# Linear attention and two dense layers: another order in the head and the first tile's steps, and k and v of batches two to four in 128 rows

**Profile.** One profiled execution on the slowest core, in us unless ns is written; L12 is line 12 of the kernel. 1 busy time (PEld: TensorE's weight loads), 2 busy tenths in 40 slices (PEclk: granted clock), 3 DMA queues, 4 the chain that ended last, 5 costly groups with the idle time before them and its releaser, 6 DMA issues.

```text
span 863.7 us, 10853 instructions
## 1 busy us (share of the span) xinstructions
PE 844.2 (98%) x4320; PEld 700.6 (81%) x4320; DVE 578.7 (67%) x992; ACT 371.4 (43%) x619; POOL 18.1 (2%) x29
## 2 busy tenths in 40 slices
PE   7899999999999999999999999999999999999998
PEld 5678878888888889988888778897788888888886
DVE  6777756453555446433557878978978887888775
ACT  4645333232332234333445444655544454445442
POOL 4000000000000000000000000000000000000000
PEclk9999999999999999999999999999999999999999
DMA  9911211111111000012221000100000010001001
GB/s 265 322 41 41 52 27 40 41 41 34 34 35 34 14 13 13 13 46 95 94 96 61 1 1 0 50 1 1 25 1 0 1 49 1 0 1 49 1 0 50
DMA packets 62466, 36.35 MB, mean 42 GB/s; under 512 B 49360, under 2 KB 52688, under 8 KB 62416
## 3 DMA queue, kind: packets, MB, share of 16 engines
q1 hardware_dynamic: 58976, 34.02, 13.8%
q10 hardware_dynamic: 3440, 1.64, 0.8%
HBM read 30.93 MB, written 4.72 MB: 41 GB/s over the span
## 4 chain that ended last, share of the span: by engine, by line
PE 86%; DVE 7%; ACT 4%; issue 1%; DMA 1%; ACTq 0%
PE banks L884 40%; PE banks L900 22%; PE banks L919 20%; PE banks L865 2%; PE banks L846 2%; DVE t L764 1%; ACT t L529 1%; DVE g L787 1%; DMA k_raw<-in_k_dram 1%; PE banks L855 1%; DVE t L759 1%; ACT wout_hi L433 1%; ACT t L531 1%; DVE wout_lo L684 1%; DVE t L754 1%
## 5 line engine op out<-in xcount | busy, mean ns | idle before, releaser
L884 PE MATMUL banks<-xhi,win_hi 128*128 128x512 f32 (+1 forms) x640 | 242.6, 379 | 5.3 <-DVE win_lo L684 3.8
L884 PE MATMUL banks<-xhi,win_lo 128*128 128x512 f32 (+1 forms) x640 | 236.2, 369 | 0.0
L884 PE MATMUL banks<-xlo,win_hi 128*128 128x512 f32 (+1 forms) x640 | 236.1, 369 | 0.0
L919 PE MATMUL banks<-wout_hi,g 128*128 128x512 f32 x576 | 190.6, 390 | 4.7 <-DVE g L787 3.8
L900 PE MATMUL banks<-g,wout_hi 128*128 128x512 f32 (+1 forms) x640 | 182.9, 370 | 0.0
L884 PEld LDWEIGHTS banks<-xhi,win_hi 128*128 128x128 f32 x640 | 120.9, 189 | 27.7 <-issue 5.0
L660 DVE SCALAR_TENSOR_TENSOR g_raw<-g_raw,s_col 128x512 f32<-128x512 f32 (+1 forms) x80 | 55.8, 698 | 127.7 <-ACT g_raw L451 127.7
L884 PEld LDWEIGHTS banks<-xlo,win_hi 128*128 128x128 f32 x640 | 121.1, 189 | 21.8 <-issue 1.0
L884 PEld LDWEIGHTS banks<-xhi,win_lo 128*128 128x128 f32 x640 | 120.9, 189 | 20.6
L900 PEld LDWEIGHTS banks<-g,wout_hi 128*128 128x128 f32 x640 | 115.1, 189 | 20.1
L919 PEld LDWEIGHTS banks<-wout_hi,g 128*128 128x128 f32 x576 | 108.2, 188 | 28.5 <-DVE g L787 6.3
(11 more groups left out here) (77 smaller groups left out, 717.3 us busy)
## 6 DMA issues: line engine op xcount, KB each, us to landing
wout_raw<-in_moe_w_out_dram SPq DMA_DIRECT2D x8, 1024.0 KB, 7.0
win_raw<-in_moe_w_in_dram SPq DMA_DIRECT2D x7, 1024.0 KB, 6.7
out_dram<-xy SPq DMA_DIRECT2D x18, 256.0 KB, 2.6
kbuf<-in_k_dram SPq DMA_DIRECT2D x24, 144.0 KB, 3.1
g_flat<-in_v_dram SPq DMA_DIRECT2D x24, 144.0 KB, 3.2
g_flat<-in_v_dram SPq DMA_DIRECT2D x4, 288.0 KB, 8.6
qbuf<-in_q_dram SPq DMA_DIRECT2D x8, 112.0 KB, 3.4
qbuf<-in_q_dram SPq DMA_DIRECT2D x8, 96.0 KB, 2.5
```

The source lines that it names most:

```text
L884: last = nc.tensor.matmul(Hb[c % ring][:, 0:w], a[:, i, cols], m, start=(i == 0 and n == 0), stop=(i == KC - 1 and n == XPASS - 1))
L919: last = nc.tensor.matmul(Y[i][:, :], g[:, slot(c), a, rows], m[:, f, :], start=(f == 0 and n == 0), stop=(f == FC - 1 and n == XPASS - 1))
```

**Old kernel.**

- median of 3 runs: 867.39 us (866.69 to 869.55)
- the profiled execution: 865.46 us, span 863.7 us
- TensorE matmul busy: 844.2 us, 98%
- VectorE busy: 578.7 us, 67%
- ScalarE busy: 371.4 us, 43%
- GpSimd busy: 18.1 us, 2%
- DMA: 36.35 MB, 62466 packets, 49360 of them under 512 B

**Computes.**

```python
# q, k, v: (4, 8, 576, 64); x: (2304, 512); w_in: (512, 2048); w_out: (2048, 512)
q_s = exp(q - max(q, -1)); q_s /= sum(q_s, -1) + 1e-9      # over the 64 elements of a row
k_s = exp(k - max(k, 2));  k_s /= sum(k_s, 2) + 1e-9       # over the 576 tokens
kv = einsum('bhsd,bhse->bhde', k_s, v)                   # (64, 64) for each batch and head
x = q_s @ kv                                                # then (b, s, h*d) = (2304, 512)
h = x @ w_in1;  x = (s * relu(h)**2 + b) @ w_out1
h = x @ w_in2;  out = (h * tanh(softplus(h))) @ w_out2
```

**Patch.** Four things are edited. In the head the transfers of k are all issued by SyncE and those of q by ScalarE, two of v move to ScalarE's queue and the first half quarter of w_in to SyncE's; two idle matmuls instead of four run ahead of the transposes and a half-width one follows each of the first three; the products of the four units are interleaved in another order on all engines. The first quarter of w_out is loaded and split in two halves. In the steps, the halves of the weights of the first tile are made ahead of the gate's own split and one or two of them a step earlier, the low half of x is made at the front of its step, and in the second layer two kinds of low half are made one step later. The later units hold k and v as 128 rows of 4 tokens and a fifth block of the last 64 tokens; for k this block is written twice, so that all 128 rows hold data, and the product reads it once.

```diff
-WARM_UP = 4
+WARM_UP = 2
+    JK = S // P + 1
+    REST = S % P
...
-        FIRST_HI = {1: ('in', 1), 2: ('out', 1), 4: ('in', 2), 6: ('out', 2), 8: ('in', 3), 10: ('out', 3)}
-        FIRST_LO = {2: ('in', 1), 3: ('out', 1), 5: ('in', 2), 8: ('out', 2), 9: ('in', 3), 12: ('out', 3)}
+        FIRST_HI = {0: ('in', 1), 1: ('out', 0), 2: ('out', 1), 4: ('in', 2), 6: ('out', 2), 8: ('in', 3), 10: ('out', 3)}
+        FIRST_LO = {1: ('in', 1), 2: ('out', 0), 3: ('out', 1), 5: ('in', 2), 8: ('out', 2), 9: ('in', 3), 12: ('out', 3)}
-        LATE_PARTS = {0: ('out', 2), 3: ('in', 3), 6: ('out', 3)}
+        LATE_HI = {0: ('out', 2), 3: ('in', 3), 6: ('out', 3)}
+        LATE_LO = {1: ('out', 2), 4: ('in', 3), 7: ('out', 3)}
...
# SyncE
                 for h in range(PAIR):
-                    sp.dma_start(n.kh[:, h], k_u[n.u, :, h]).then_inc(k_in, 16)
+                    head = k[n.pos, PAIR * n.p + h]
+                    sp.dma_start(n.kh[:, h, 0:JK - 1, :],
+                                 head[0:S - REST, :].rearrange("(r j) d -> r j d", j=JK - 1)).then_inc(k_in, 16)
+                    sp.dma_start(n.kh[:, h, JK - 1, :],
+                                 head[S - REST:S, :].unsqueeze(0).to_broadcast([2, REST, D])).then_inc(k_in, 16)
...
-            for p in range(0, NP, 2):
-                load_q0(sp, Unit(0, p))
-            for p in range(0, NP, 2):
+            for p in range(NP):
                 load_k0(sp, Unit(0, p))
-            for p in range(NP):
-                load_v0(Unit(0, p))
+            for p in range(2, NP):
+                load_v0(sp, Unit(0, p))
+            half = win_cols(0, 'first')
+            sp.dma_start(win_raw[:, :, half], w_in_d[0][:, :, half]).then_inc(win_first, 16)
             load_win(0, 0)
...
-            load_wout(0, 0)
+            half = wout_rows(0, 'first')
+            sp.dma_start(wout_raw[:, half, :], w_out_d[0][:, half, :]).then_inc(wout_first, 16)
             load_q(Unit(1, 0))
             load_k(Unit(1, 0))
             load_win(0, 1)
+            load_wout(0, 0)
             load_wout(0, 1)
             load_v(Unit(1, 0))
...
# ScalarE
-            for p in range(NP - 1):
+            for p in range(NP):
                 q_exp(Unit(0, p))
-            k_exp0(Unit(0, 0))
-            q_exp(Unit(0, NP - 1))
-            k_exp0(Unit(0, 1))
-            k_back(Unit(0, 0))
-            k_exp0(Unit(0, 2))
-            k_exp0(Unit(0, 3))
-            k_back(Unit(0, 2))
-            win_hi_part(0, 'first')
-            for p in range(NP):
-                take_qT(Unit(0, p))
-                if p == NP - 1:
-                    x_hi(Unit(0, 0))
-            for p in range(1, NP):
-                x_hi(Unit(0, p))
+                k_exp0(Unit(0, p))
+            for p in range(2, NP):
+                k_back(Unit(0, p))
+            take_qT(Unit(0, 0))
+            take_qT(Unit(0, 1))
+            win_hi_part(0, 'first')
+            x_hi(Unit(0, 0))
+            take_qT(Unit(0, 2))
+            x_hi(Unit(0, 1))
+            take_qT(Unit(0, 3))
+            x_hi(Unit(0, 2))
+            x_hi(Unit(0, 3))
...
                 relu(c, WIDTH[pos])
+                if pos == 0 and f in FIRST_HI:
+                    kind, i = FIRST_HI[f]
+                    hi_part(kind, 0, i)
                 g_hi(c, WIDTH[pos])
...
-                if pos == 0 and f in FIRST_HI:
-                    kind, i = FIRST_HI[f]
-                    hi_part(kind, 0, i)
...
# VectorE, in a step
+                if unit_at(c - 5):
+                    x_lo(unit_at(c - 5))
                 if unit_at(c - 3) and unit_at(c - 3).has_kv:
                     kv_norm(unit_at(c - 3))
...
+                if behind and behind.fresh:
+                    k_shift(behind)
                 square(c, w)
-                if unit_at(c - 1) and unit_at(c - 1).has_kv:
-                    k_shift(unit_at(c - 1))
-                if unit_at(c - 5):
-                    x_lo(unit_at(c - 5))
+                if behind and behind.has_kv and not behind.fresh:
+                    k_shift(behind)
+                if pos == 0 and f in FIRST_LO:
+                    kind, part = FIRST_LO[f]
+                    lo_part(kind, 0, part)
                 g_lo(c, w)
...
# VectorE, second layer
-                if c < END and split_at(pos, f) is not None:
-                    split_lo(pos + 1, split_at(pos, f))
+                if c < END and f and split_at(pos, f - 1) is not None:
+                    split_lo(pos + 1, split_at(pos, f - 1))
...
# TensorE
-                for j in range(J):
+                for j in range(n.kn):
                     for h in range(PAIR):
                         rows = slice(h * D, (h + 1) * D)
-                        last = nc.tensor.matmul(n.kv_bank[rows, 0:n.ve], n.kj[:, j, rows], n.v[:, h, j, :],
-                                                start=(j == 0), stop=(j == J - 1))
+                        s = SP if n.first else P if j < JK - 1 else REST
+                        last = nc.tensor.matmul(n.kv_bank[rows, 0:n.ve], n.kj[0:s, j, rows], n.v[0:s, h, j, :],
+                                                start=(j == 0), stop=(j == n.kn - 1))
...
-            for p in range(NP):
+            for p in range(NP - 1):
                 k_transpose0(Unit(0, p))
-            for p in range(NP):
-                k_return0(Unit(0, p))
+                idle_product(TILE // 2)
+            k_return0(Unit(0, 0))
+            k_transpose0(Unit(0, 3))
+            k_return0(Unit(0, 1))
             kv_product(Unit(0, 0))
+            k_return0(Unit(0, 2))
             kv_product(Unit(0, 1))
+            k_return0(Unit(0, 3))
+            kv_product(Unit(0, 2))
             q_transpose(Unit(0, 0))
+            kv_product(Unit(0, 3))
             q_transpose(Unit(0, 1))
-            kv_product(Unit(0, 2))
-            kv_product(Unit(0, 3))
+            x_product(Unit(0, 0))
+            x_product(Unit(0, 1))
             q_transpose(Unit(0, 2))
-            x_product(Unit(0, 0))
+            x_product(Unit(0, 2))
             q_transpose(Unit(0, 3))
-            for p in range(1, NP):
-                x_product(Unit(0, p))
+            x_product(Unit(0, 3))
```

More of the change, by code:

```diff
@@ L32, in linear_attention_moe_kernel @@
     SP = S // J
-    HALF = S // 2
+    JK = S // P + 1
+    REST = S % P
     FULL = N // TILE
@@ L41, in linear_attention_moe_kernel @@
     NEXTRA = B - 1
-    assert SP <= P and KC == NP == 4 and STEPS == 4 and NEXTRA + 1 == FULL and LAST % P == 0
+    assert 2 * REST == P and KC == NP == 4 and STEPS == 4 and NEXTRA + 1 == FULL and LAST % P == 0
     k_u = k.rearrange("b (g h) (s j) d -> (b g) s h j d", h=PAIR, j=J)
@@ L85, in linear_attention_moe_kernel @@
         shared = at[0]
-        kbuf, _ = place("kbuf", [P, PAIR * J * D])
+        kbuf, _ = place("kbuf", [P, PAIR * JK * D])
         qbuf, _ = place("qbuf", [P, TILE])
@@ L153, in __init__ @@
                 self.has_kv, self.parts = pos < B, segments(pos)
-                self.k = xy[0:SP, p, TILE:TILE + PAIR * J * D] if first else kbuf[0:SP, :]
+                self.k = xy[0:SP, p, TILE:TILE + PAIR * J * D] if first else kbuf[:]
                 start = TILE + PAIR * J * D
@@ L157, in __init__ @@
                 self.v = (g_flat[0:SP, p, 0:PAIR * J * D].rearrange("s (h j e) -> s h j e", h=PAIR, j=J) if first else
-                          g_flat[0:SP, HB - 1, 0:PAIR * J * VW].rearrange("s (h j e) -> s h j e", h=PAIR, j=J))
+                          g_flat[:, HB - 1, 0:PAIR * JK * VW].rearrange("s (h j e) -> s h j e", h=PAIR, j=JK))
                 self.ve = D if first else VW
@@ L166, in __init__ @@
                 self.x_bank = bank(p) if first else Hb[3]
-                self.kj = self.k.rearrange("s (j n) -> s j n", j=J)
-                self.kh = self.k.rearrange("s (j h d) -> s h j d", j=J, h=PAIR)
+                self.kn = J if first else JK
+                self.kj = self.k.rearrange("s (j n) -> s j n", j=self.kn)
+                self.kh = self.k.rearrange("s (j h d) -> s h j d", j=self.kn, h=PAIR)
                 self.qj = self.q.rearrange("s (j n) -> s j n", j=self.n)
@@ L186, in linear_attention_moe_kernel @@
         k_in, q_in, v_in = sem("k_in"), sem("q_in"), sem("v_in")
-        win_first = sem("win_first")
+        win_first, wout_first = sem("win_first"), sem("wout_first")
         win_in = [sem(f"win_in{i}") for i in range(NG)]
@@ L197, in linear_attention_moe_kernel, with chunks, wout_rows @@
         win_ready, wout_ready = sem("win_ready"), sem("wout_ready")
-        SPLIT_ORDER = [('in', 0, 'first')] + [(w, layer, i) for layer in range(2) for i in range(NG) for w in ('in', 'out')]
-        FIRST_HI = {1: ('in', 1), 2: ('out', 1), 4: ('in', 2), 6: ('out', 2), 8: ('in', 3), 10: ('out', 3)}
-        FIRST_LO = {2: ('in', 1), 3: ('out', 1), 5: ('in', 2), 8: ('out', 2), 9: ('in', 3), 12: ('out', 3)}
```

(181 more changed lines are left out.)

2 lines of the change are left out of this document (removed).

**Predicted.** TensorE, busy for 98% of the span, was taken to set the end. Savings of 3.5 + 2 + 1.4 + 1.8 = 8.7 us from 867.4 us gave about 859 us, between 855 and 864.

**After the run.** The kernel now needs 0.86% less time.

The changed kernel takes 859.91 us (858.28 to 862.12) against 867.24 us (865.91 to 869.55), 5 runs each: 7.3 us less, a ratio of 0.9914 with a 95% interval of 0.9889 to 0.9938. The span went from 863.7 to 856.5 us. The total is where it was forecast, but not the parts. The head became 7.1 us longer, and the steps behind it 14.3 us shorter.

The account below looks back on a forecast made before the run.

Parts of the forecast that it names:

- The largest idle stretch, in the first tile: First tile: making the second weight quarter's halves one step earlier, ahead of the gate's splitting, saves 3.5 us of 5.3 us.
- The loss held back for ScalarE sitting on the transfer: First tile: ScalarE would wait for the 1 MB transfer ahead of its next rectifier, so only 3.5 us was counted.
- The head: Before the first step: k first on one queue, half the idle products gone, first attention output split earlier; 2 us less.
- The subtraction of the attention output at the front of its step: In its step: moving the subtraction to the front removes TensorE's 1.4 us wait on it.
- k and v in 128 rows: Attention products: 20 matmuls in place of 24, about 0.15 us less, 12 times, 1.8 us in all.
- The second layer's later low halves: Second layer: weight halves and tile splits that come a step later were expected to save nothing nameable.

**Why the total was right and three of its terms were wrong.**

The main cause of the 7.3 us: VectorE's and ScalarE's pieces of weight and tile splitting were moved to places in the steps where TensorE no longer waits for them or for the work behind them. With the first tile's halves back at their old places the changed kernel took 867.2 us, 7.3 us more; with the second layer's low halves back it took 865.8 us, 5.9 us more. The reordered head takes 7.2 us away again: with the old head the changed kernel took 852.7 us.

- *The largest idle stretch, in the first tile: counted 3.5 us of 5.3.* Right in mechanism, too small: 7.0 us by the two traces (33.51 to 26.53 us from the first step to the first later attention product). The view of waits gives 3.84 + 1.17 = 5.0 us, counted from the modelled end of the instruction before; from start to start on TensorE these two gaps are 5.5 us longer than the same places elsewhere. The slow clock behind them cost about 1.6 us: seven matmuls started 0.43 us apart in place of 0.23. VectorE began the low half 7.8 us after the first step's start in place of 17.4 us. The loss held back for ScalarE sitting on the transfer did not come: ScalarE waited for no weight transfer in the steps, and with the old head, where the first step came at 26.04 us, TensorE still had no wait behind it. The run that put these halves back also joined the first quarter of w_out again and moved its transfer, so the shares of place, step and split stay open.
- *The head: counted 2 us less.* Wrong in sign: 7.1 us more. The prediction took it that k "now goes first on one queue" and so lands sooner. SyncE issues eight k transfers, and its queue is busy with them from 0.72 to 9.9 us; before, SyncE and ScalarE issued four each and were done at 4.8 and 5.6 us. TensorE's waits for k grew from 2.1 to 4.3 us. With the transfers alone put back it took 857.5 us, 2.4 us less, which is at the edge of what these runs can tell apart. The Trainium skill, in "DMA: Bandwidth & Descriptors", section "Issuing engines are not separate DMA queues", says that issuing from several engines saves only the issuing time, which is usually small beside the DMA itself; here the issuing of the eight took 9.2 us, more than the 7.3 us that one of them took from issue to landing (median), and k from one queue or two, with the transfers of q, v and the first weights moved along, made 2.4 us. The larger part is the order of computing, 4.5 us (855.4 us with it alone put back): the fourth unit's transposes start at 16.67 us without a wait for k, where before the last twelve started at 11.07 us. The idle products, of which the prediction counted half as gone, are two full ones ahead of k and three half-width ones between the transposes, 0.9 us each (the first of them falls into a wait for k), and the interleaved order has waits of its own: 1.44 us for VectorE's copy of k, and two times 0.69 us for ScalarE's copy of q. How the 4.5 us divides among these was not measured by itself. A third thing is that the changed head ran at the lower clock level until about 17 us: six transposes took 1.17 to 1.22 us, against 1.18 us for twelve before. The granted clock of this profile reads 1.00 there, but in the profile with the second layer's low halves put back the same six took the same 1.17 us at a granted clock of 0.50. With the old order put back alone the stretch was slow too (0.55 to 0.60 from 12 to 20 us), so this does not explain the 4.5 us; what it cost against the kernel before, no run shows.
- *The subtraction of the attention output at the front of its step: counted 1.4 us.* Right by the trace: the wait of 1.42 us near 124 us is gone. No run had it alone.
- *k and v in 128 rows: counted 1.8 us, by pricing a matmul at 0.92 us / 24.* Wrong: 0. From the first matmul to the next product's it is 0.88 us for 20 and was 0.85 us for 24, in all twelve products. In one such product the sixteen 128-row ones start within 0.61 us (38 ns each), and the four 64-row ones take 0.27 us until the next product starts. With 96 rows put back it took 858.4 us, which can't be told from 859.9 us, and 0.8 us less by the trace behind the head.
- *The second layer's later low halves: "save nothing that I can name".* Wrong, and the largest omission: 5.9 us by the run with them put back, 6.1 us by the two traces. TensorE's waits there were in the view of waits, 3.8 and 0.9 us, and the chain was not followed behind them. ScalarE and VectorE made both halves in the same step, ScalarE behind its own part of the gate; VectorE arrived first and stood 2.94 us, with ready work of the gate behind it. One step later the high half is there. The same held for a quarter of w_out at 499 us, again 2.94 us, and for the low half of x at 589 us, 1.33 us. How much each kind gave was not measured. The Trainium skill, in "PSUM — Partial Sum Buffer", section "Engine vs sequencer instructions", calls the queues of these two engines strict FIFO. The trace agrees: the gate's work stood behind the 2.94 us. The five waits of TensorE are 4.7 us as the view counts them, from modelled ends. From start to start of the matmuls the same five gaps are 5.4 us longer than the usual 0.23 us (0.12 us behind matmuls of 256 columns), and the matmul behind each of them starts another 0.1 us late: 5.9 us, which is nearly all of it.

In sum, by the traces: +7.1 - 7.0 - 1.2 - 6.1 = -7.2 us, where 1.2 us holds the subtraction's gain less what the 128 rows cost. That the forecast of 8.7 us less came close was luck: an unseen gain of 6 us and an unseen loss of 9 us nearly met, with a first tile that gave 3.5 us more than counted.

**What to carry to other kernels.**

When two in-order engines share a job, put the second engine's half a step behind the first's: a wait of 2.9 us in front of it delays everything that stands behind it. Before pricing any term, ask of every wait of the bounding engine in the whole span who made it late; small ones (3.8 us in four pieces) can be worth more than the part that one is looking at. Judge each stage by itself when a change edits several: here one edit took back half of what the others gave.

**What the runs showed of the hardware.**

The time of a small fp32 product did not fall with the number of its matmuls: 24 of 96 rows took 0.85 us, and 20 (16 of 128 rows and 4 of 64) 0.88 us, for the same 576 tokens of two heads. After a wait of 3.84 us (5.58 us in the run with the old halves in the first tile) the next seven matmuls started 0.43 us apart in place of 0.23 us: the lower clock level (1.2 GHz, in place of 2.4), with a granted clock of 0.57 from 44 to 48 us. The shorter waits in the second layer, 0.4 to 1.6 us, left the granted clock at 1.00. In the head the lower level showed in the transposes of k too, six in 1.17 to 1.22 us in place of 0.66 to 0.69 us.
